# Slots and MoE tiles in one written-out list, with shorter first slots and slot phases on GpSimd

### What is the reference?

```python
mag = np.sqrt(a_re * a_re + a_im * a_im)
scale = np.minimum(mag, 0.999) / (mag + 1e-06)
a_re_n, a_im_n = (a_re * scale, a_im * scale)
for t in range(S):
    ...
    S_re, S_im = (ar * S_re - ai * S_im + kv, ar * S_im + ai * S_re)   # kv: outer product of k and v at t
    y[:, :, t] = np.einsum('bhd,bhde->bhe', q[:, :, t], S_re)
x = y.transpose(0, 2, 1, 3).reshape(3072, 384)
x = (silu(x @ w_gate) * (x @ w_val)) @ w_out        # 384 -> 1536 -> 384
out = maximum(maximum(x @ w1, x @ w2), x @ w3) @ w_out2    # 384 -> 768 -> 384
```

### What does the change do?

All engines walk one list, `order()`, in which every slot and every MoE part has a place; the loops are gone. Slots 0 and 1 get closer places and 8 idle matmuls a level in the place of 12. The phases of slots 1 and 2, and the scans of both, go from VectorE to GpSimd, with buffers of their own for slot 1; slot 3's rotation goes from GpSimd to VectorE. The copies that drain the transposes of slots 0 and 1 alternate between ScalarE and VectorE. ScalarE builds the masks in GpSimd's place. In the dense stretch the phases of the next slot move from the end of a slot to places counted from the last rotation.

```diff
+def early_attention(start):
+    every = 1.42
+    steps = [(0.43 * i, ("T", i)) for i in range(TURNS)]
+    steps += [(1.4, ("L", 0)), (1.45, "M"), (1.5, "W"), (2.65, ("B", 0))]
+    steps += [x for x in score_steps(3.2, every, 0.0, every) if x[1] != ("L", 0)]
+    steps += [(14.9, ("K", 0)), (15.0, ("K", 1)), (15.1, ("K", 2)), (15.7, "U"), (16.7, ("Y", 0)), (16.8, ("Y", 1))]
+    return [(start + at, a) for at, a in steps]
...
+def phases(first):
+    steps = ((0.0, "a0"), (0.6, "d0"), (0.65, "d1"), (1.0, "a1"), (2.1, "d2"), (2.2, "d3"), (2.3, "unit"), (3.1, "a2"),
+             (3.5, "d4"), (4.3, "d5"))
+    return [(first + at, a) for at, a in steps]
+
+def factors(local, on_dve):
+    steps = [(local, "bp"), (local + 8.8, "pre"), (local + 9.2, "c0"), (local + 10.8, "c1"), (local + 12.4, "c2")]
+    return steps + ([(local + 12.45, "rk"), (local + 12.5, "rq")] if on_dve else [])
+
+def order(lag=0.0):
...
+    put(0, early_attention(-37.6))
+    put(0, [(-33.7, "bp"), (-32.0, "d6"), (-23.2, "pre"), (-23.0, "c0"), (-22.95, "c1"), (-22.9, "c2"),
+            (-21.4, "rk"), (-21.3, "rq")])
+    put(1, [(-34.6, "a0"), (-29.8, "a1"), (-14.6, "a2")])
+    put(1, early_attention(-18.8))
+    put(1, [(-8.9, "bp"), (-7.0, "d6"), (-1.7, "pre"), (-1.6, "c0"), (-1.55, "c1"), (-1.5, "c2"),
+            (-1.4, "rk"), (-1.3, "rq")])
+    start, turned = 0.0, 4.2
+    for p in range(EARLY, TOTAL):
+        shift = max(0.0, turned - start)
+        put(p, [(start + shift + at, a) for at, a in attention()])
+        length = sum(parts(f) for f in MOE_FILLS[p % QUADS])
+        if p + 1 < TOTAL:
+            first = max(turned + 2.0, start - sum(parts(f) for f in MOE_FILLS[(p + 1) % QUADS]) + 22.0)
+            put(p, phases(first))
+            local = max(first + 10.6, start + shift + 4.6)
+            put(p, [(max(first + 5.1, start + shift + 6.2), "d6"), *factors(local, p + 1 <= LAST_ROTATED_BY_DVE)])
+            turned = local + (14.0 if p + 1 <= LAST_ROTATED_BY_DVE else 16.2)
+        start += length
...
-                        idle_work(12 if step_n < STEPS - 1 else 6)
+                        idle_work(8 if step_n < STEPS - 1 else 4)
...
+                    if is_early(b, p) and i % 2:
+                        return
...
-            for a in ("a0", "a1", "a2", "bp", "pre"):
-                step(0, -1, a)
+            for place, a in ((-1, "a0"), (-1, "a1"), (0, "a0"), (-1, "a2"), (0, "a1")):
+                step(0, place, a)
             act.wait_ge(consts, 1)
-            for a in ("a0", "a1", "a2"):
-                step(0, 0, a)
...
+            build_masks()
+            for place, a in ((0, "a2"), (-1, "bp"), (-1, "pre")):
+                step(0, place, a)
+            for kind, p, a in order():
+                if kind == "att":
+                    step(0, p, a)
+                else:
+                    moe_fill(0, p, *a)
...
-            for a in ("d0", "d1", "d2", "d3", "unit", "phase", *(("chain", j) for j in range(1, J)), "d4", "d5", "d6", "norm",
-                      *(("scan", 2 ** i) for i in range(6)), "c0", "c1", "c2", "rk", "rq"):
+            for a in ("d0", "d1", "d2", "d3", "unit", "phase", *(("chain", j) for j in range(1, J)), "d4", "norm",
+                      *(("scan", 2 ** i) for i in range(6)), "d5", "c0", "c1", "c2", "rk", "d6", "rq"):
                 step(0, -1, a)
-            dve.wait_ge(consts, 1)
-            for a in ("d0", "d1", "d2", "d3", "unit", "d4", "d5"):
-                step(0, 0, a)
+            dve.wait_ge(masks_ready, 1)
...
+            unit_parts(1, ("d0", "d2", "d3", "unit"))
+            magnitude_terms(1)
+            local_products(1)
+            unit_parts(2, ("d0",))
+            scans(1)
+            unit_parts(2, ("d2", "d3", "unit"))
+            local_products(2)
+            magnitude_terms(2)
+            scans(2)
+            for p in range(EARLY + 1, TOTAL):
+                local_products(p)
+                scans(p)
+                if p > LAST_ROTATED_BY_DVE:
+                    turns(p)
```

More of the change, by code:

```diff
@@ L80, with score_steps @@
 LAG = 1.15
-N_DVE, N_DVE_PHASE, N_TURN, N_CHAIN = (12, 11), 10, 38, 23
+N_DVE = (12, 11)
 N_LEVELS, N_MK = 7, 6
-AHEAD = ("a0", "d0", "d1", "a1", "d2", "d3", "unit", "a2", "d4", "d5")
+TOTAL = B * SLOTS
+MOE_FILLS = [list(range(0, 25)), list(range(25, FILLS))]
+ON_POOL, LAST_ROTATED_BY_DVE = (1, 2), 3
 def parts(f):
     return K1 // KM if F_O1 <= f < F_W else K2 // KM if f >= F_O2 else 1
-def score_steps(start, every, head):
-    at = [start + every * i for i in range(STEPS)] + [start + every * (STEPS - 1) + 1.0]
+def score_steps(start, every, head, scale=1.0):
+    at = [start + every * i for i in range(STEPS)] + [start + every * (STEPS - 1) + scale]
@@ L135, in early_slot @@
[L135 to L150, removed]
+    steps += [(at[i - 1] + (0.35 if i > 6 else -0.4) * scale, ("L", i)) for i in range(2, STEPS + 1)]
@@ new lines, in score_steps @@
+    steps += [(at[i - 1] + 0.3 * scale, ("Q", i)) for i in range(1, STEPS + 1)]
+    steps += [(at[i] + 0.9 * scale, ("D", i)) for i in range(STEPS)]
+    steps += [(at[i] - 0.05 * scale, ("B", i)) for i in range(1, 7)]
+    steps += [(at[5] + scale, "X")]
+    return steps
+def early_attention(start):
[5 more added lines that the diff above has]
+    return [(start + at, a) for at, a in steps]
@@ new lines, in factors, with put @@
+def factors(local, on_dve):
+    steps = [(local, "bp"), (local + 8.8, "pre"), (local + 9.2, "c0"), (local + 10.8, "c1"), (local + 12.4, "c2")]
+    return steps + ([(local + 12.45, "rk"), (local + 12.5, "rq")] if on_dve else [])
+def order(lag=0.0):
+    steps = []
+    def put(p, items):
+        steps.extend((at, ("att", p, a)) for at, a in items)
+    put(0, early_attention(-37.6))
[17 more added lines that the diff above has]
+        start += length
+    start = 0.0
+    for p in range(EARLY, TOTAL + QUADS):
+        for f in MOE_FILLS[p % QUADS]:
+            for i in range(parts(f)):
+                late = min(lag, 0.3) if F_O2 - 2 <= f < F_O2 or f == F_W - 1 else lag
+                steps.append((start + 0.5 + (late if i == parts(f) - 1 else 0), ("moe", p // QUADS - 1, (f, i))))
+                start += 1.0
+    return [x for _, x in sorted(steps, key=lambda x: x[0])]
@@ L241, in quad_of @@
             return p % QUADS
-        def has(b, p, a):
-            norm = isinstance(a, str) and a not in ("M", "W", "X", "U")
-            return not (isinstance(b, int) and norm and p + (a in AHEAD) + 1 >= SLOTS)
         def is_early(b, p):
-            return isinstance(b, int) and b == 0 and p < EARLY
+            return p < EARLY
         def second(b, p):
-            return is_early(b, p) and p == 1
+            return p == 1
         def planes_of(b, p):
@@ L265, in wait, with phase_value, on_dve_value, tmp_of @@
                 eng.wait_ge(s, value)
-        def ended(b, p, i):
-            return isinstance(b, int) and b == B - 1 and (p, i) > (SLOTS - 1, TR_PRE)
+        turn_order = [(p, {"bp": TR_BP, "pre": TR_PRE}.get(a) if isinstance(a, str) else
+                       {"T": 0, "K": TR_K, "Y": TR_Y}[a[0]] + a[1])
+                      for kind, p, a in order() if kind == "att" and (a in ("bp", "pre") or a[0] in ("T", "K", "Y"))]
+        turn_at = {(-1, TR_BP): 0, (-1, TR_PRE): 1, **{x: i + 2 for i, x in enumerate(turn_order)}}
         def tr_at(p, i):
-            return (p * TR_SLOT + i) % 2 if p >= 0 else i - TR_BP
+            return turn_at[p, i] % 2
         def tr_value(b, p, i):
-            if p < 0:
-                return 1
-            return b * (SLOTS * TR_SLOT // 2) + ((p * TR_SLOT + i + 2 - 2 * ended(b, p, i)) // 2 + 1)
+            return turn_at[p, i] // 2 + 1
+        def phase_value(b, p, n, i):
+            return i if p <= 1 else (p - 1) * n + i
+        def on_dve_value(b, p):
+            return 1 if p == 0 else p - len(ON_POOL) + 1
+        def tmp_of(b, p):
+            return tmp_early if second(b, p) else tmp
         def sc_value(b, p, i):
@@ L294, in last_y @@
         def last_y(eng, b, p):
-            if isinstance(b, int) and b == 0 and p == 0:
+            if p == 0:
                 return
@@ L343, in level_step, with chain @@
             return h.bit_length()
-        def chain(eng, link, planes, j):
-            t, n = chain_tmp[:].rearrange("x (c e) d -> x c e d", c=2), J * D
+        def chain(eng, link, planes, j, products):
+            t, n = products.rearrange("x (c e) d -> x c e d", c=2), J * D
             before = free(planes, 2 * n + (j - 1) * D, [[0, 2], [-n, 2], [1, D]])
@@ L382, in scan, with unit_phase @@
                 last.then_inc(bp_ready, 1)
+        def unit_phase(eng, link, b, p, a):
+            un, t, own = un_of(b, p), tmp_of(b, p), second(b, p)
+            if a == "d0":
+                eng.wait_ge(squares[own], phase_value(b, p, 2, 2))
+                link(eng.tensor_tensor(t[:, 0], t[:, 0], t[:, 1], ALU.add))
```

(175 more changed lines are left out.)

170 lines of the change are left out of this document (52 added, 118 removed).

### Where does the old version spend its time?

The page is one execution under the profiler, slowest core; times in us unless marked ns, Lnnn a source line. Parts: engine busy times, 40 slices in busy tenths (PEclk is TensorE's granted clock), DMA queues, the critical chain, the costliest instruction groups (busy, mean ns, idle before and its releaser), DMA issues.

```text
span 1390.4 us, 30742 instructions
## 1 busy us (share of the span) xinstructions
PE 1254.2 (90%) x12128; PEld 793.7 (57%) x12128; DVE 836.4 (60%) x1221; ACT 547.8 (39%) x1136; POOL 544.8 (39%) x720
## 2 busy tenths in 40 slices
PE   0477689999999989999999989999999999999998
PEld 0366556665565556665565556665565556665555
DVE  7788767673958557673958547673858556341101
ACT  2534444545363344545353344534353343421100
POOL 3404082733646443733645443643645443000000
PEclk9996789999999999999999999999999999999999
DMA  3940101010010201010010201010010100000000
GB/s 84 238 139 19 42 12 41 13 36 27 2 43 3 64 8 40 14 36 26 2 43 3 59 13 40 15 36 26 2 43 3 49 13 1 10 2 18 0 0 17
DMA packets 55549, 44.59 MB, mean 32 GB/s; under 512 B 39904, under 2 KB 45280, under 8 KB 55392
## 3 DMA queue, kind: packets, MB, share of 16 engines
q1 hardware_dynamic: 51936, 37.76, 10.8%
q10 hardware_dynamic: 3456, 4.72, 0.9%
HBM read 37.75 MB, written 7.08 MB: 32 GB/s over the span
## 4 chain that ended last, share of the span: by engine, by line
PE 62%; POOL 14%; issue 10%; DVE 8%; ACT 3%; POOLq 1%; DMA 1%; DVEq 0%; SPq 0%; ACTq 0%
PE mo L493 17%; PE mo L479 16%; PE mo L486 14%; POOL chain_tmp L350 4%; POOL bp_tmp L374 3%; PE mo L500 3%; POOL un L351 3%; PE sc L571 2%; PE mo L508 2%; POOL bp L378 2%; PE sc L577 2%; POOL bp L377 2%; PE sc L600 1%; PE tr L590 1%; PE tr L537 1%
## 5 line engine op out<-in xcount | busy, mean ns | idle before, releaser
L493 PE MATMUL mo<-x2T,w_sb 128*128 128x384 f32 x864 | 298.2, 494 | 4.7 <-ACT x2T L675 4.7
L493 PEld LDWEIGHTS mo<-x2T,w_sb 128*128 128x128 f32 x864 | 157.8, 190 | 106.8 <-ACT x2T L675 7.1
L479 PE MATMUL mo<-xT,wv_sb 128*128 128x384 f32 x576 | 209.9, 501 | 0.0
L479 PE MATMUL mo<-xT,wg_sb 128*128 128x384 f32 x576 | 203.7, 490 | 0.0
L486 PE MATMUL mo<-h,wo_sb 128*128 128x384 f32 x576 | 198.5, 490 | 0.0
L479 PEld LDWEIGHTS mo<-xT,wg_sb 128*128 128x128 f32 x576 | 108.2, 192 | 69.9 <-issue 1.8
L486 PEld LDWEIGHTS mo<-h,wo_sb 128*128 128x128 f32 x576 | 105.0, 190 | 63.5 <-issue 1.4
L903 DVE TENSOR_TENSOR QT<-QT,MB 96x768 f32<-96x768 f32 x96 | 113.6, 1183 | 43.4 <-PE sc L571 25.2
L479 PEld LDWEIGHTS mo<-xT,wv_sb 128*128 128x128 f32 x576 | 103.4, 191 | 57.3 <-issue 1.2
L893 DVE TENSOR_TENSOR KT<-KT,MB 96x768 f32<-96x768 f32 x96 | 130.5, 1360 | 4.6 <-DVE h L862 4.5
L775 ACT COPY MK<-KT 96x768 f32<-96x768 f32 x80 | 73.7, 921 | 134.2 <-DVE KT L893 131.6
(11 more groups left out here) (133 smaller groups left out, 1844.4 us busy)
## 6 DMA issues: line engine op xcount, KB each, us to landing
kn<-in_k_dram SPq DMA_DIRECT2D x16, 288.0 KB, 4.5
qn<-in_q_dram SPq DMA_DIRECT2D x16, 288.0 KB, 4.5
out_dram<-x2T ACTq DMA_DIRECT2D x24, 192.0 KB, 1.9
un<-in_a_re_dram SPq DMA_DIRECT2D x15, 288.0 KB, 3.2
un<-in_a_im_dram SPq DMA_DIRECT2D x15, 288.0 KB, 3.3
w_sb<-in_moe_w_dram SPq DMA_DIRECT2D x3, 1152.0 KB, 15.9
v_turned<-in_v_dram SPq DMA_DIRECT2D x8, 288.0 KB
wo_sb<-in_moe_w_out_dram SPq DMA_DIRECT2D x1, 2304.0 KB, 21.2
```

What stands on the lines that cost most here:

```text
L479: last = nc.tensor.matmul(mo[bank][:, 0:TOK], w[:, c, g * P:(g + 1) * P], xT[:, c, :], start=c == 0, stop=c == KM - 1)
L493: last = nc.tensor.matmul(mo[bank][:, 0:TOK], w3_sb[i][:, c, g * P:(g + 1) * P], x2T[:, c, :], start=c == 0, stop=c == KM - 1)
```

### How long did it take before?

| what | value |
|---|---|
| median of 3 runs | 1390.56 us (1389.56 to 1391.63) |
| the profiled execution's own time; its span | 1392.18 us; 1390.4 us |
| busy share of the span: PE, DVE, ACT, POOL | 90%, 60%, 39%, 39% |
| PE busy in 0 to 150 us, 150 to 195 us | 75.4 us, 28.0 us |
| PE busy in 480 to 1340 us | 827.7 of 860 us |
| granted TensorE clock at 90 to 105, 105 to 120, 120 to 135, 135 to 150 us | 0.83, 0.50, 0.76, 1.00 |
| first 110 us, a load of a plane or of k or q: issue to landing | 3.2 to 5.2 us, median 4.2 |

### What happened to the run time?

Change in run time: +4.1%.

The changed kernel took 1447.41 us (median of 4 runs, 1446.05 to 1452.84) against 1391.1 us for the kernel before on the same chip: 1.0412 times as long, 95% interval 1.0382 to 1.0441. The profiled execution has a span of 1445.6 us, 55.2 us more than before.

What follows compares the result with a forecast made beforehand. TensorE was taken to bound the dense stretch, held even, and chains across the engines the start ahead of it. Dense start 176 - 165 = 11 us won; 1390.6 - 11 = about 1379 us, range 1364 to 1393.

Steps and rivals of the forecast that it cites:

- The dense stretch stays even: From MoE's start on: TensorE's matmuls stay the same and the stretch was taken as even, with no loss.
- TensorE is busy for 828 of 860 us from 480 to 1340 us, so the stretch is TensorE's: Dense stretch, 480 to 1340 us: TensorE busy for 828 of 860 us, so the change acts only ahead of it.
- The way to slower: Dense slots: rotations landing just ahead of the transposes, a 2 us wait in each of 13, about 1405 us; slower 0.15.
- ScalarE stands until about 84 us for slot 2's load, and GpSimd with it: Start: slot 2's load, issued at 78.2 and 79.9 us, holds both engines until about 84 us; 10 us won are lost.
- Slot 0's first scores at 49 us, slot 1's at 121 us, MoE near 165 us: Start: slot 0's first scores move from 59.2 to about 49 us, slot 1's come near 121, MoE begins near 165.
- the sum's own mark: Dense start before the change, put at about 176 us: unbroken run from 190.3 us, less about 14 us of useful work.
- the 11 us to be won: Start of the dense stretch: from about 176 us before to MoE near 165 us after, 11 us won.

### Why was the prediction wrong?

The forecast was 1379 us, faster by 11 us; the kernel was slower by 56 us.

*The dense stretch stays even.* This is the step that failed. The dense stretch is the time from the first MoE part on (MoE stands for the two MLPs), in which TensorE mixes the slots' attention steps with the MLPs' matmuls. The prediction put its loss at nothing, and it took 45 of the 55 us by which the span grew. The main cause is the new place of the next slot's phases (the steps that norm a_re and a_im). In the new list they start late (slot 3's only after MoE has begun) and stand at or near the start of slots 2 to 7, between the copies that drain a slot's transposes and its first score levels. ScalarE and VectorE work their lists in order, so a table load of 1.28 us and three activations (3.4 us in all) delay the last copies on ScalarE, and TensorE, in order too, stands for 3 to 5 us before the first scores of a slot, and in several slots again before the next levels. It shows from two sides. With the old places alone put back in the changed kernel, the way from slot 2's to slot 15's first scores took 1007.4 us, where it took 1012.1 us before and 1051.7 us in the changed kernel, and the time fell from 1447.4 to 1415.5 us. With the new places alone put into the old kernel, the slots got 9.0 us longer each on average, and the kernel took 1499.3 us. No step was added; only the order inside the lists had changed. ScalarE did get more to do by it, 14 more table loads in this last kernel, but that is one of 1.28 us a slot.

*TensorE is busy for 828 of 860 us from 480 to 1340 us, so the stretch is TensorE's.* The reading was right, and in the changed kernel it is still busy for 821.8 us there. But some 30 of the 45 us fell ahead of 480 us, up to slot 5's first scores at 458 us: from 205 to 480 us TensorE was busy for 240.7 of 275 us (before, from 190 to 480 us, 281.5 of 290). A full stretch under one order does not show what another order would do. Each stand costs more than itself: in slot 4, 5.9 us more idle and 6.2 us more busy time for the same matmuls, of which the granted clock, 0.95 on average in place of 1.00, explains some 4 us (an estimate from these two clocks and the slot's 83.6 us). Behind two stands of slot 3 the clock was 0.50 (1.2 GHz) for stretches of 3 us.

*The way to slower: rotations just ahead of the transposes, 2 us in each of 13 slots, 1405 us.* That the loss would come at the start of the dense slots was right; the link and the size were not. The rotation of k and q is in none of TensorE's waits behind 180 us; the phases on ScalarE and VectorE hold the copies it waits for. And the cost was 4 to 12 us in slots 2 to 6, falling to nothing from slot 9 on, as the phases catch up by some 1.2 MoE parts a slot and end within 2 parts of where they stood before.

*ScalarE stands until about 84 us for slot 2's load, and GpSimd with it.* Right: the load landed at 84.8 us, ScalarE waited 19.3 us and GpSimd 35.1 us for it, and TensorE 11.5 us for the level copy behind it. But the stand was not what set the start. With slot 2's squares (its first step on ScalarE) moved behind slot 0's levels the kernel took 1441.9 us, 5.5 us less: GpSimd's own phases and local products of slot 2, 31 us in a row, were next in line. With the old places put back as well it took 1409.8 us, and what was left of the loss lay at the start: slot 2's first scores came 24.3 us later than before, and from there to slot 15's it took 8.8 us less.

*Slot 0's first scores at 49 us, slot 1's at 121 us, MoE near 165 us.* They came at 67.8, 140.7 and 180.1 us. The step left out that GpSimd's new work slows VectorE's. Beside GpSimd's phases of slot 1, VectorE's eleven local products of slot 0 took 17.4 us in place of 7.6, after phases that were slowed as well, so that ScalarE's copy of their result ran at 37.3 us in place of 23.6. With GpSimd held back until these products were done (on top of the old places and the later squares; 1409.0 us), each took 0.36 us again, but then VectorE's scans were slowed in their place (a median of 1.59 us in place of 0.88), and slot 0's first scores came only 2.3 us sooner. By the sum's own mark, a dense start worth 176 us before, the 11 us to be won became 4 us lost: even with an even dense stretch the kernel would have come out near 1395 us (an estimate, 1390.6 + 4) and not faster. By the first MoE part itself, which ran at 170.1 us before, 10 us were lost; the 45 us above are counted from there.

### What carries over to other kernels?

A step that keeps its work and only moves in an in-order list can cost more than the work it was moved for: look at what stands around its new place on each engine, above all between a transpose's copy and the matmul that needs it, and check every repetition, as places that drift put each slot somewhere else. Ask, too, how the stretch that looks full would stand under the new order, and read its start as well as its middle. An early start that leaves preparation undone is paid back in the dense stretch, with interest, if the preparation then cuts into the copies that feed the matmuls: with the new places alone in the old kernel, slot 2's first scores came 11.7 us sooner, and slots 2 to 15 took 117.3 us longer. Work given to GpSimd isn't free for VectorE: take durations for the sum from rows in which both are busy.

### What did the runs show of the hardware?

In these rows VectorE's products are held while GpSimd's instructions run. The timeline of the changed kernel, VectorE's rows and then GpSimd's:

```profile
20.23 0.26 DVE L383 TENSOR_TENSOR un<-chain_tmp 128x96 f32<-128x96 f32 x1
20.52 1.52 DVE L382 TENSOR_TENSOR chain_tmp<-un 128x192 f32<-128x192 f32 x1
22.07 0.62 DVE L383 TENSOR_TENSOR un<-chain_tmp 128x96 f32<-128x96 f32 x1
22.72 1.56 DVE L382 TENSOR_TENSOR chain_tmp<-un 128x192 f32<-128x192 f32 x1
```

```profile
20.42 1.41 POOL L469 TENSOR_TENSOR h<-h 128x576 f32<-128x576 f32 x1 [2.22 <-ACT h L828]
21.91 0.67 POOL L470 TENSOR_SCALAR h<-h 128x576 f32<-128x576 f32 x1
22.66 1.40 POOL L472 TENSOR_TENSOR h<-h 128x576 f32<-128x576 f32 x1
```

L382's product, which takes 0.36 us alone, takes 1.52 and 1.56 us when it starts just behind a GpSimd instruction, and ends about 0.2 us after that instruction does. The size was not expected: four times, for a small instruction beside a long one. The Trainium skill, "GPSIMD Engine Reference", section "Specifications", says that GpSimd shares its interfaces to SBUF with VectorE and that instructions of VectorE with two SBUF inputs contend there; these rows agree.

A switch of ScalarE's activation table took 1.28 us in every such row (45 in the changed kernel). The Trainium skill, "ScalarE: Activation LUTs", section "What ACT_TABLE_LOAD costs", gives about 1283 ns for the load itself, and the rows agree.
